# A gated expansion by seven block products for three of four batches

**Trace summary.** One profiled execution on the slowest core, in us unless ns is written; L12 is line 12 of the kernel. 1 busy time (PEld: TensorE's weight loads), 2 busy tenths in 40 slices (PEclk: granted clock), 3 DMA queues, 4 the chain that ended last, 5 costly groups with the idle time before them and its releaser, 6 DMA issues.

```text
span 802.6 us, 15132 instructions
## 1 busy us (share of the span) xinstructions
PE 791.8 (99%) x6020; PEld 706.7 (88%) x6020; DVE 440.0 (55%) x832; ACT 295.0 (37%) x851; POOL 273.8 (34%) x363
## 2 busy tenths in 40 slices
PE   8999999999999999999999999999999999999997
PEld 7779899999999998887888988888889899898996
DVE  6888876463854457475312231313138976486663
ACT  5757543463345212322311221222124433344332
POOL 3895873577355662220200731432401400000000
PEclk9999999999999999999999999999999999999999
DMA  8874422244050121012060110020100010200102
GB/s 179 224 189 120 92 61 50 67 93 93 16 133 19 49 85 53 1 44 88 2 220 3 34 58 8 1 66 0 66 1 1 2 53 1 66 1 2 53 1 66
DMA packets 79086, 47.36 MB, mean 59 GB/s; under 512 B 60176, under 2 KB 69416, under 8 KB 79016
## 3 DMA queue, kind: packets, MB, share of 16 engines
q1 hardware_dynamic: 77160, 42.01, 19.8%
q10 hardware_dynamic: 1856, 4.39, 1.5%
HBM read 37.99 MB, written 8.40 MB: 58 GB/s over the span
## 4 chain that ended last, share of the span: by engine, by line
PE 89%; POOL 5%; DMA 2%; DVE 1%; ACT 1%; issue 1%; SPq 0%; DVEq 0%; POOLq 0%; ACTq 0%
PE banks L919 17%; PE banks L898 17%; PE banks L1016 13%; PE banks L1033 12%; PE banks L860 7%; PE banks L876 7%; PE banks L819 4%; PE banks L688 2%; PE banks L761 2%; PE banks L788 1%; PE banks L674 1%; PE banks L721 1%; PE banks L745 1%; PE banks L707 1%; PE banks L733 1%
## 5 line engine op out<-in xcount | busy, mean ns | idle before, releaser
L1463 DVE SCALAR_TENSOR_TENSOR hw<-banks,hw 128x512 fp32r<-128x512 f32 (+1 forms) x40 | 25.5, 638 | 143.0 <-ACT hw L1160 143.0
L898 PE MATMUL banks<-unw,w1bH 128*128 128x512 f32 (+1 forms) x320 | 90.7, 368 | 0.0
L919 PE MATMUL banks<-hw,w2bH 128*128 128x512 f32 (+1 forms) x320 | 90.7, 368 | 0.0
L1160 ACT ACTIVATE hw<-banks 128x512 fp32r<-128x512 f32 (+1 forms) x40 | 22.2, 555 | 148.7 <-PE banks L898 148.6
L1016 PE MATMUL banks<-x2H,wiL 128*128 128x288 f32 x256 | 75.4, 295 | 0.0
L1016 PE MATMUL banks<-x2L,wiH 128*128 128x288 f32 x256 | 75.4, 295 | 0.0
L1016 PE MATMUL banks<-x2H,wiH 128*128 128x288 f32 x256 | 75.4, 294 | 0.0
L1821 POOL TENSOR_TENSOR accw<-accw,rstd_bc 128x512 f32<-128x512 f32 (+1 forms) x20 | 23.2, 1184 | 130.7 <-DVE accw L1480 50.5
L898 PEld LDWEIGHTS banks<-unw,w1bH 128*128 128x128 f32 x320 | 58.1, 189 | 10.0
L919 PEld LDWEIGHTS banks<-hw,w2bH 128*128 128x128 f32 x320 | 58.0, 189 | 10.0
L898 PE MATMUL banks<-unw,w1bL 128*128 128x512 f32 (+1 forms) x160 | 58.9, 368 | 0.0
(11 more groups left out here) (200 smaller groups left out, 2086.3 us busy)
## 6 DMA issues: line engine op xcount, KB each, us to landing
qk_in<-in_q SPq DMA_DIRECT2D x32, 144.0 KB, 3.9
qk_in<-in_k SPq DMA_DIRECT2D x32, 144.0 KB, 3.2
v_grp<-in_v SPq DMA_DIRECT2D x16, 288.0 KB
v_win<-in_v SPq DMA_DIRECT2D x32, 122.5 KB
out<-ostage SPq DMA_DIRECT2D x15, 256.0 KB, 2.4
accw<-acc_dram SPq DMA_DIRECT2D x7, 512.0 KB, 4.3
w1araw<-in_moe_w_ch SPq DMA_DIRECT2D x4, 512.0 KB, 5.7
w2araw<-in_moe_w_ch SPq DMA_DIRECT2D x4, 512.0 KB, 5.5
```

The costliest lines, as they stand in the source:

```text
L898: last = nc.tensor.matmul(wide_bank(m)[:, width(k)], w[wp][:, t, P * m:P * m + P], unw[:, SLOT[t], xp, width(k)], start=(t == 0 and i == 0 ...
L919: last = nc.tensor.matmul(acc_bank(d)[:, width(k)], w[wp][:, m, P * d:P * d + P], h_wide(p)[:, m % 2, xp, width(k)], start=(m == 0 and i = ...
L1160: nc.scalar.activation(h_wide(p)[:, m % 2, 0, cols], wide_bank(m)[:, cols], ACT.Relu).then_inc(hwH_ok, 1)
L1463: nc.vector.scalar_tensor_tensor(h[:, m % 2, 1, cols], wide_bank(m)[:, cols], 0.0, h[:, m % 2, 0, cols].bitcast(F32), ALU.max, ALU.subtrac ...
```

**Starting point.**

| | before |
|---|---|
| time, median of 2 | 804.89 us (804.76 to 805.02) |
| profiled execution, its span | 802.6 us |
| TensorE busy | 791.8 us (99%), 6020 matmuls |
| VectorE busy | 440.0 us (55%) |
| ScalarE busy | 295.0 us (37%) |
| GpSimd busy | 273.8 us (34%) |
| chain that ended last | TensorE 89%, GpSimd 5% |
| of it, expansion L1016 and contraction L1033 | 13% and 12% |

**Reference program.**

```python
def _moe2_ref(x, w_in, conv_w, w_out):       # x (4, 576, 512), w_in (512, 1024), conv_w (3, 1024), w_out (1024, 512)
    h = np.maximum(x @ w_in, 0.0)            # the expansion
    hp = ...                                 # h with one row of zeros ahead and behind
    for k in range(3):
        conv_out += conv_w[k][None, None, :] * hp[:, k:k + S, :]
    gate = 1.0 / (1.0 + np.exp(-conv_out))
    return (h * gate @ w_out).astype(np.float32)   # the contraction
```

**Change tried.** Batch 0 keeps its form. For batches 1 to 3 the expansion is a product of a 2 x 2 block weight (input halves x hidden halves) with a 2 x 2 block of tokens (input halves x token halves), done as the Winograd form of Strassen's scheme: seven block products in place of eight, for four pairs of channels (j and j + 4). Four sums of weight blocks are made once on GpSimd, rounded on ScalarE; four sums of token blocks (three and one in place) are made for each batch on GpSimd. The seven products of a pair go through banks 5 to 7 and are put together by seven additions on VectorE and a copy on ScalarE. The first convolution step moves from VectorE to ScalarE in all batches. The last residual of the layer before loses its waits on the first batch's channels and runs behind the weight sums. The order of the contractions changes, too.

```diff
+        PRODUCTS = (("A11", X11), ("A12", X21), (2, T2), (0, T1), (1, X12), ("A22", T4), (3, X22))
+            sp.wait_ge(hw_full, MA * (NW + FP))
+            sp.dma_start(sraw[:], wi_v).then_inc(s_in, 16)
...
+            def product(b, j, which, to):
+                left, right = PRODUCTS[which]
+                if j == 0 and right in V_BLOCKS:
+                    pe.wait_ge(x2L_v, low_ready_v(b, right))
+                elif j == 0:
+                    pe.wait_ge(x2L_p, low_ready_p(b, right))
+                if j == 0 and b == 1 and left in SLOWEST:
+                    pe.wait_ge(sL_ok, left + 1)
...
+                for t in range(2):
...
+                    for i, (wp, xp) in enumerate(THREE):
+                        last = nc.tensor.matmul(to[:, 0:HS], w[wp], x[xp][:, t], start=(t == 0 and i == 0),
+                                                stop=(t == 1 and i == 2))
+                last.then_inc(prod, 1)
+            def products_one(b, j):
+                u = pair(b, j)
+                if u == 0:
+                    pe.wait_ge(h2_relu, 2 * M2)
+                else:
+                    pe.wait_ge(added, 7 * u)
+                product(b, j, 0, bank[5])
+                product(b, j, 1, bank[6])
+                product(b, j, 2, bank[7])
+                pe.wait_ge(copied, u + 1)
+                product(b, j, 3, bank[5])
+                pe.wait_ge(added, 7 * u + 2)
+                product(b, j, 4, bank[6])
+            def products_two(b, j):
+                u = pair(b, j)
+                product(b, j, 5, bank[7])
+                pe.wait_ge(added, 7 * u + 5)
+                product(b, j, 6, bank[5])
...
+            for m in range(M2):
+                expand2(m)
+                if m >= LAG:
+                    contract2(0, m - LAG)
+            for b in range(1, B):
+                contract2(b - 1, M2 - 4)
+                contract2(b - 1, M2 - 3)
+                for j in range(PB):
+                    products_one(b, j)
+                    if j != 1:
+                        contract2(*((b - 1, M2 - 2) if j == 0 else (b, 2 * j - 4)))
+                    products_two(b, j)
+                    if j != 1:
+                        contract2(*((b - 1, M2 - 1) if j == 0 else (b, 2 * j - 3)))
+            for k in range(M2 - 4, M2):
+                contract2(B - 1, k)
```

ScalarE, batches 1 to 3:

```diff
+            for b in range(1, B):
+                for j in range(PB):
+                    n = M2 * b + 2 * j
+                    later = list(LATER_H[b]) if j == PB - 1 and b + 1 < B else []
+                    keep_first(b, j)
+                    if j:
+                        sigmoid(n - 1)
+                        round_hg(b, 2 * j - 2)
+                        round_hg(b, 2 * j - 1)
+                    for i in later[0:3]:
+                        round_x2(b + 1, i)
+                    relu_both(b, j)
+                    first_tap(b, 2 * j)
+                    relu_halves(b, j)
+                    first_tap(b, 2 * j + 1)
+                    for i in later[3:5]:
+                        round_x2(b + 1, i)
+                    if j == 0:
+                        keep_out(b - 1)
+                    sigmoid(n)
+                    for i in later[5:7]:
+                        round_x2(b + 1, i)
```

VectorE, batches 1 to 3 (`convolve` is the second and third convolution step of a channel, `weight` the product with the gate, `low_hg` the low part):

```diff
+            def add_part(b, j, which):
+                u = pair(b, j)
+                to, source, product, first = (
+                    (parts[1][:], bank[7], 3, parts[0]), (parts[0][:], bank[6], 2, parts[0]),
+                    (parts[3][:], bank[5], 4, parts[1]), (parts[2][:], bank[6], 5, parts[1]),
+                    (hpad[0][:, 1 + HS:1 + S], bank[5], 4, parts[2]), (hpad[0][:, 1:1 + HS], bank[7], 6, parts[2]),
+                    (hpad[1][:, 1 + HS:1 + S], bank[5], 7, parts[3]))[which]
+                dve.wait_ge(prod, 7 * u + product)
...
+                nc.vector.tensor_tensor(to, source[:, 0:HS], first[:], ALU.add).then_inc(added, 1)
...
+            for b in range(1, B):
+                for j in range(PB):
+                    coming = j == PB - 1 and b + 1 < B
+                    for which in range(3):
+                        add_part(b, j, which)
+                    if j:
+                        weight(b, 2 * j - 2)
+                    add_part(b, j, 3)
+                    add_part(b, j, 4)
+                    if j:
+                        weight(b, 2 * j - 1)
+                        low_hg(b, 2 * j - 2)
+                        low_hg(b, 2 * j - 1)
+                    if coming:
+                        low_x2(b + 1, X11)
+                    add_part(b, j, 5)
+                    add_part(b, j, 6)
+                    if j == 0:
+                        keep_out(b - 1)
+                    convolve(b, 2 * j)
+                    if coming:
+                        low_x2(b + 1, X21)
+                    convolve(b, 2 * j + 1)
```

GpSimd, after its share of the layer before:

```diff
+            weight_sums()
+            for i in range(PB):
+                make_t(1, i)
+            pool.wait_ge(bc_loaded, 16 * NW)
+            for d in range(PB):
+                scale(NW - 1, d)
+            for i in range(PB):
+                low_s(i)
+            for d in range(PB):
+                last = add_scaled(NW - 1, d)
+            last.then_inc(x_fin, 1)
+            for i in P_BLOCKS:
+                low_t(1, i)
+            for b in range(2, B):
+                for i in range(PB):
+                    make_t(b, i)
+                for i in P_BLOCKS:
+                    low_t(b, i)
```

More of the change, by code:

```diff
@@ L391, in program @@
         top[0] = scratch_at
[L392 to L397, removed]
         FULL = S // P
@@ L401, in program @@
         NG = 4
-        top[0] += (wa_at - top[0]) % 512
+        assert (top[0] - wa_at) % 512 == 0
         hgH = sb("hgH", [P, NG, SF], F32R)
         hgL = sb("hgL", [P, NG, SF], F32R)
+        x2H = sb("x2H", [P, 7, 2, HS], F32R)
+        tL_at = top[0]
+        tL = sb("tL", [P, 3, 2, HS], F32R)
+        tR = nc.alloc_sbuf_tensor_at("tR", [P, 3, 2, HS], F32, offset=tL_at)
+        xL = nc.alloc_sbuf_tensor_at("xL", [P, PB, B * S], F32R, offset=base)
+        x_bL = xL[:].rearrange("p c (b s) -> p b c s", b=B)
+        conv = [sb(f"conv{u}", [P, S]) for u in range(2)]
+        gate = [sb(f"gate{u}", [P, S]) for u in range(2)]
         remH = sb("remH", [P, M2, 2 * REM], F32R)
         remL = sb("remL", [P, M2, 2 * REM], F32R)
-        ostage = sb("ostage", [P, FULL + 1, D])
-        assert top[0] <= accw_at
+        top[0] += (wa_at - top[0]) % 512
+        sH = sb("sH", [P, 4, 2, FF2 // 2], F32R)
+        ostage_at = accw_at + 4 * PB * WT - 4 * (FULL + 1) * D
+        assert top[0] <= ostage_at
+        ostage = nc.alloc_sbuf_tensor_at("ostage", [P, FULL + 1, D], F32, offset=ostage_at)
+        top[0] = rstd_at + 4 * WT
+        hpad.append(sb("hpad1", [P, S + 2]))
+        sraw = nc.alloc_sbuf_tensor_at("sraw", [P, PB, FF2], F32, offset=un_at)
+        sL = nc.alloc_sbuf_tensor_at("sL", [P, PB, FF2], F32R, offset=un_at)
+        part_at = [wa_at + 4 * FF2 * kt + 2 * FF2 + 16384 * low for low in range(2) for kt in range(2)]
+        parts = [nc.alloc_sbuf_tensor_at(f"part{i}", [P, HS], F32, offset=part_at[i]) for i in range(4)]
         banks = [ctx.enter_context(nc.psum_tensor(f"banks{i}", [P, 2, 512], F32)) for i in range(4)]
@@ L471, in program @@
             sem(n) for n in ("wiH_ok", "wiL_ok", "woH_ok", "woL_ok", "cw_flipped", "cw_ok", "pads_zero"))
-        x2H_ok, x2L_ok = sem("x2H_ok"), sem("x2L_ok")
+        x2H_ok, x2L_v, x2L_p = sem("x2H_ok"), sem("x2L_v"), sem("x2L_p")
+        s_in, s_made, sH_ok, sL_ok, t_made = (sem(n) for n in ("s_in", "s_made", "sH_ok", "sL_ok", "t_made"))
+        prod, copied, added, tapped = sem("prod"), sem("copied"), sem("added"), sem("tapped")
         h2_full, h2_relu, c_step, gated, hg_ok, hgH_ok, hgL_ok, hg_used = (
@@ L488, in stores, with x_block, raw_block, low_block @@
             return tiles_full(b) + b // 2
+        X11, X21, X22, X12, T1, T2, T4 = range(7)
+        XCOLS = ((0, 0), (1, 0), (1, 1), (0, 1))
+        FIRST_H = (X11, X21, X12, X22)
+        LATER_H = ((T1, T2, T4, X11, X21, X12, X22), (X11, X21, T1, T2, X12, T4, X22), (X11, X21, T1, T2, X12, T4, X22))
+        V_BLOCKS, P_BLOCKS = (X11, X21, X22), (T2, T1, T4, X12)
+        def x_block(b, i):
+            kt, c = XCOLS[i]
+            return x_b[:, b, 2 * kt:2 * kt + 2, HS * c:HS * c + HS]
+        def raw_block(b, i):
+            return tR[:, i - T1] if i >= T1 else x_block(b, i)
+        def low_block(b, i):
+            if i >= T1:
+                return tL[:, i - T1]
+            kt, c = XCOLS[i]
+            return x_bL[:, b, 2 * kt:2 * kt + 2, HS * c:HS * c + HS]
+        def high_ready(b, i):
+            return PB + 7 * (b - 1) + LATER_H[b - 1].index(i) + 1
+        def low_ready_v(b, i):
+            return (FIRST_H.index(i) if b == 0 else PB + 3 * (b - 1) + V_BLOCKS.index(i)) + 1
+        def low_ready_p(b, i):
+            return PB * (b - 1) + P_BLOCKS.index(i) + 1
```

(213 more changed lines are left out.)

65 lines of the change are left out of this document (41 added, 24 removed).

**After the run.** Slower: a run takes 6.2% more time than it did.

The changed kernel took 855.04 us (854.57 to 855.51) against 804.89 us: 1.062 of the time before, 95% interval 1.0603 to 1.0637, 50.2 us slower.

A forecast was written before the change was run, and what follows sets the result against it. It took TensorE, without gaps in the gated part, as the bound, its count of matmuls setting the time: 804.9 - 9.5 (matmuls removed) + 21 (VectorE's lateness) + 3 (GpSimd stall) = 819.4 us, range 809 to 827.

The forecast's parts named there:

- The step that failed: Ahead of batch 1's third product: twelve more GpSimd operations, weights loaded only after the last wide expansion, estimated 3 us of stall.
- The matmuls removed: Expansion in the last three batches: 192 to 168 matmuls each, 72 x 132 ns = 9.5 us saved, 1.2% of the kernel.
- Pairs 1 and 2 of a batch: Batches 1 to 3: VectorE's lateness loses some 5 us in pair 1, 2 us in pair 2; 21 us in three.
- The additions, 0.45 us each: VectorE, per pair of channels: seven additions of 288 elements, estimated at 0.42 to 0.45 us each, 3.0 us.
- The way to 803 us: Gated part: waits overlap better than laid out, VectorE's lateness costs under 3 us a batch, time about 803 us.

**Why the prediction was wrong.**

It forecast 819.4 us, within 809 to 827; the kernel took 855.04 us. The direction was right and the size was not.

**The main cause, which the prediction did not have.** GpSimd's sums of weight and token blocks stop VectorE. While one of them runs, a VectorE operation that reads two operands from SBUF waits for its end: in the changed kernel the first four convolution steps of batch 0 took 2.77 to 2.92 us each, against 0.82 us before, beside GpSimd operations of 2.39 to 2.79 us. With all of the new GpSimd operations cut to 8 columns the kernel took 827.8 us, 27.3 us less. And eight such operations on memory that nothing reads, put into the kernel before, made it 15.4 us slower. The cost is VectorE's time, not the wait for a result: no wait of TensorE, ScalarE or VectorE in the gated part of the changed kernel ends on a GpSimd operation. Between the profiled executions with and without these operations, 853.7 and 825.5 us, TensorE's idle time differs by 17.0 us and its busy time, for the same matmuls, by 11.2 us.

The Trainium skill, "SBUF — State Buffer", section "Who interferes with whom", says that a VectorE instruction with two SBUF inputs contends with a GpSimd instruction that reads SBUF, and calls the port pair that the two share an exclusive lock. The traces agree, 2.83 us against 0.82 us, and so do the additions, which read one operand from PSUM and kept their 0.44 to 0.46 us at every place in the trace.

The kernel before already had the sign, in batch 0, where the last residual of the layer before runs on GpSimd. Its timelines there (start us, length us):

```profile
612.64 1.29 POOL L1821 TENSOR_TENSOR accw<-accw,rstd_bc 128x512 f32<-128x512 f32 x1 [32.06 <-DVE remL L1649]
612.62 1.64 DVE L1629 TENSOR_SCALAR conv<-hpad,cw 128x576 f32<-128x576 f32 x1
```

The same convolution step took 0.52 us where GpSimd was idle. It cost nothing there, as TensorE never waited in that stretch.

**The step that failed.** "GpSimd has twelve more operations ahead of batch 1's third product ...; as an estimate I put 3 us of stall there." It counted GpSimd's work only as the time until its results are there. The first product did come late, but since VectorE had fallen behind in batch 0: 63.4 us for the work that took 42.1 us, 21.3 us lost and not 3. Of that 13.7 us came back with the GpSimd operations cut. The same happens at each change of batch, where the token sums run beside VectorE: another 14.5 us came back in the three batches in the same run, and the prediction had nothing for them.

**The matmuls removed.** 72 matmuls at 132 ns, 9.5 us, and 5948 of 6020 are left. Right in number. But the price holds only for a TensorE without gaps: after 7.2 us of idleness its matmuls started 0.24 us apart in place of 0.13 us, and the changed kernel's TensorE is busy 14.4 us longer with 72 matmuls less, so the matmuls that are left cost 23.9 us more than in the kernel before. The prediction left the clock out. With the new GpSimd operations cut short, TensorE is busy 3.2 us longer than in the kernel before; with the additions cut, too, 4.4 us shorter. How much of it is the clock and how much the slower start behind each gap was not separated.

The Trainium skill, "TensorE: Matmul & The Clock Gate", section "What's actually happening", has the clock fall to 1.2 GHz when the engine is idle; the rows agree, with a granted clock of 0.64 in the 14.3 us in which TensorE was busy for 6.1 us, and 1.00 in the kernel before.

**Pairs 1 and 2 of a batch.** The prediction laid out pair 1 of a batch's channel pairs (counted from 0), which has no contraction to hide VectorE's work, as 10.5 us in place of 5.6, and 2 us more in pair 2: 21 us in three batches. In the run with the long GpSimd operations cut, pair 1 of batch 1 went from 660.8 to 670.7 us, 9.9 us, and pair 2 waited for 1.6 us more on its first products. The mechanism and the size hold in that batch. The additions, 0.45 us each, were right; cutting them as well, on top of the GpSimd operations, gave 8.3 us back, and putting the output copy later in the changed kernel 4.8 us. (The way to 803 us that the prediction named as its strongest doubt lies below its own range, and by its terms it needs about 1.5 us a batch, not just under 3.)

**What it missed beside that.** Even with GpSimd's part out, the three batches lose 177.8 - (162.5 - 9.5) = 24.8 us, near the 21, but batch 0 still loses 7.6 us (647.7 against 640.1). There the first block product waits 3.2 us for the tokens' low part on VectorE, which comes behind the whole of batch 0's last channel, and three contractions stand between the last expansion of batch 0 and that product, where five did before. GpSimd has a share in this, too: its eight operations on the residual of the layer before stayed whole in that run, and the change had gathered them into two blocks. Beside the first block, convolution steps and gate product took 1.26 to 1.82 us in place of 0.75 to 0.82, and TensorE waited 2.4 us for the relu; beside the second, three of the last low parts ahead of the tokens' took 1.31, 1.78 and 1.29 us in place of 0.22, 0.68 and 0.22. So the 27.3 us may not be all that GpSimd costs. This part was read from the trace and not tried.

The sum, in the measured times: 804.9 - 9.5, plus 27.3 for GpSimd's new operations holding up VectorE, plus about 32 for the passage from batch 0 to batch 1, VectorE's order and work, and the clock, is 855. Of those 32 us, 8.3 are the additions; how the rest divides between the order, the chain through both engines and the clock stays open. Moving one contraction from a batch's pair 0 into its pair 1 did not settle it: 829.5 against 827.8 us.

**What to carry to other kernels.**

An engine's idle time is free only if its work takes nothing from the engine that feeds the critical one. Before elementwise work goes to GpSimd, look what VectorE does in those microseconds: each GpSimd operation on SBUF may cost one VectorE operation its whole length, so few and short ones, put where VectorE waits or reads PSUM, should be the ones to have; no run here tried that placing. And 1.2% less matmul work was worth little here, where TensorE had no gaps and the replacement runs through two other engines and three banks: the gaps cost their length and the slower matmuls after them.

**What the runs showed of the hardware.**

- What a collision adds goes by what is left of GpSimd's operation, and hardly by the length of VectorE's: 64 elements took 2.42 us in place of 0.22, and 576 elements 2.83 us in place of 0.82, beside GpSimd operations of 2.4 to 2.6 us.
- The two engines alternate one for one. Eight GpSimd operations of 1,024 elements in a row, 21.64 us in all, went past seven VectorE operations of 2.60 to 2.89 us each, and part of an eighth (1.71 us).
- It hits the form with one tensor and a scalar column, too: the first convolution step on VectorE took 2.69 us in a collision, against 0.52 us alone. The mean of 0.67 us in the kernel before already holds five collisions, of 1.12 to 1.64 us.
- VectorE additions with one operand in PSUM were not held up, all 84 took 0.44 to 0.46 us: one of 0.46 us at 705.83 us ran inside a GpSimd operation from 704.90 to 706.66 us.
